# Second attention's gate sums and y on GpSimd, factors spread by a product, single waits between the first stages

**Profiler page.** One profiled execution on the slowest core, in us unless ns is written; L12 is line 12 of the kernel. 1 busy time (PEld: TensorE's weight loads), 2 busy tenths in 40 slices (PEclk: granted clock), 3 DMA queues, 4 the chain that ended last, 5 costly groups with the idle time before them and its releaser, 6 DMA issues.

```text
span 981.0 us, 16793 instructions
## 1 busy us (share of the span) xinstructions
PE 902.3 (92%) x5228; PEld 762.1 (78%) x5228; DVE 498.1 (51%) x1279; ACT 447.2 (46%) x1146; POOL 191.5 (20%) x246
## 2 busy tenths in 40 slices
PE   7899989899959999999999999999989898979896
PEld 4777777777747788888888888888988787969775
DVE  4787888888838634221131122112155676575762
ACT  3787777777835323211020111011145565656662
POOL 3445454444330000000000000000015142150300
PEclk9999999999979999999999999999989898989987
DMA  8655565655301132300000000000001111112111
GB/s 202 150 137 155 133 156 134 153 136 149 82 25 43 49 123 86 87 1 1 1 1 1 0 1 1 1 1 1 1 1 49 35 31 44 50 46 70 43 59 64
DMA packets 94852, 61.31 MB, mean 62 GB/s; under 512 B 68288, under 2 KB 76720, under 8 KB 94800
## 3 DMA queue, kind: packets, MB, share of 16 engines
q1 hardware_dynamic: 93600, 60.33, 23.4%
q10 hardware_dynamic: 1200, 0.30, 0.1%
HBM read 41.53 MB, written 4.92 MB: 47 GB/s over the span
## 4 chain that ended last, share of the span: by engine, by line
PE 83%; issue 7%; DVE 4%; ACT 3%; DMA 2%; POOL 1%; SPq 0%; POOLq 0%; DVEq 0%; ACTq 0%
PE slot L830 11%; PE slot L831 11%; PE slot L832 11%; PE ptp L874 8%; PE ptp L830 7%; PE ptp L832 7%; PE ptp L831 7%; PE O L904 6%; PE slot L854 5%; PE slot L855 4%; PE slot L955 2%; PE ptp L888 1%; PE slot L858 1%; PE slot L996 1%; PE slot L960 1%
## 5 line engine op out<-in xcount | busy, mean ns | idle before, releaser
L1621 DVE SCALAR_TENSOR_TENSOR hlo<-ptp,hhi 128x512 fp32r<-128x512 f32 (+1 forms) x80 | 51.0, 638 | 282.6 <-ACT hhi L1312 282.6
L1312 ACT ACTIVATE hhi<-ptp 128x512 fp32r<-128x512 f32 (+1 forms) x80 | 44.4, 555 | 324.4 <-PE ptp L832 324.4
L1172 ACT ACTIVATE Pb<-biased,row_min 64x576 f32<-64x576 f32 (+4 forms) x240 | 144.8, 603 | 94.3 <-DVE row_min L1420 92.5
L874 PE MATMUL ptp<-identf,Pb 128*128 128x128 f32 (+1 forms) x720 | 115.1, 269 | 43.4 <-issue 41.8
L1431 DVE TENSOR_TENSOR PTlo<-ptp,PThi 128x320 fp32r<-128x320 f32 (+4 forms) x240 | 116.2, 485 | 20.3 <-ACT PThi L1185 16.3
L874 PEld LDWEIGHTS ptp<-identf,Pb 128*128 128x128 f32 (+1 forms) x720 | 72.8, 142 | 64.1 <-issue 58.4
L830 PE MATMUL slot<-hhi,w2hi 128*128 128x512 f32 (+1 forms) x320 | 117.9, 368 | 0.3 <-DVE hlo L1621 0.3
L832 PE MATMUL ptp<-uhi,w1lo 128*128 128x512 f32 (+1 forms) x320 | 117.7, 368 | 0.0
L832 PE MATMUL slot<-hhi,w2lo 128*128 128x512 f32 (+1 forms) x320 | 117.7, 368 | 0.0
L830 PE MATMUL ptp<-uhi,w1hi 128*128 128x512 f32 (+1 forms) x320 | 117.7, 368 | 0.0
L831 PE MATMUL ptp<-ulo,w1hi 128*128 128x512 f32 (+1 forms) x320 | 117.7, 368 | 0.0
(11 more groups left out here) (165 smaller groups left out, 1781.6 us busy)
## 6 DMA issues: line engine op xcount, KB each, us to landing
KX<-QK SPq DMA_DIRECT2D x48, 288.0 KB, 4.0
ncum<-neg_cum SPq DMA_DIRECT2D x32, 288.0 KB, 3.9
norm<-factors SPq DMA_DIRECT2D x48, 144.0 KB, 3.0
qkn<-in_q SPq DMA_DIRECT2D x32, 128.0 KB, 3.1
vn<-in_v SPq DMA_DIRECT2D x32, 128.0 KB, 3.0
w1raw<-in_moe_w_ch SPq DMA_DIRECT2D x16, 256.0 KB, 2.9
w2raw<-in_moe_w_ch SPq DMA_DIRECT2D x16, 256.0 KB, 3.1
out<-osb SPq DMA_DIRECT2D x16, 256.0 KB, 2.0
```

What stands on the lines that cost most here:

```text
L874: last = pe.transpose(ptp[n % 2][:, j * w:(j + 1) * w], Pb[i][0:w, j * P:(j + 1) * P], identf[0:w, 0:w])
L1172: act.activation(Pb[i][0:w, 0:n], biased[0:w, m % 2, 0:n], ACT.Exp, bias=row_min[0:w, m % 10:m % 10 + 1], scale=-1.0, accum_out=row_sum[u] ...
L1621: dve.scalar_tensor_tensor(out=hlo[f % 2][:, 0:n], in0=hidden_bank(c, f), scalar=0.0, in1=hhi[f % 2][:, 0:n], op0=ALU.max, op1=ALU.subtrac ...
```

**Timings so far.**

| | before |
|---|---|
| median time | 979.53 us |
| profiled execution: time / span | 983.14 us / 981.0 us |
| PE busy | 902.3 us (92%) |
| DVE, ACT, POOL busy | 498.1, 447.2, 191.5 us |
| mean granted TensorE clock | 0.965 of full speed |
| chain that ended last | PE 83%, issue 7%, DVE 4%, ACT 3%, DMA 2%, POOL 1% |

**Task.**

```
def _attn_ref(q, k, v, s):                      # q, k, v: 4 x 8 x 576 x 64
    scores = scale * np.matmul(q, k.transpose(0, 1, 3, 2))
    cum = np.cumsum(np.maximum(s, 0.0), axis=-1)
    bias = -(cum[:, :, :, None] - cum[:, :, None, :])
    scores = np.where(causal, -1000000000.0, scores + np.minimum(bias, 0.0))
    attn = np.exp(scores - np.max(scores, axis=-1, keepdims=True))
    attn = attn / (np.sum(attn, axis=-1, keepdims=True) + 1e-09)
    return np.matmul(attn, v)

def _moe_ref(x, U, V, w_ch1, w_ch2):            # x: 4 x 576 x 512, w_ch1: 512 x 2048
    h = x.transpose(0, 2, 1) @ U @ V
    u = x + h.transpose(0, 2, 1)
    return u + np.maximum(u @ w_ch1, 0.0) @ w_ch2

def _moe2_ref(x, w_gate, wq, wk, wv, wo):       # four experts, head size 64
    logits = x @ w_gate
    topk = np.argpartition(-logits, 2, axis=-1)[..., :2]
    w = softmax of the two chosen logits (sum + 1e-09)
    for e in range(4):
        a = causal softmax of scale * (x @ wq[e]) @ (x @ wk[e]).T
        ye = a @ (x @ wv[e]) @ wo[e]
        out += (weight of e for the token, or 0) * ye
```

**Modification.** GpSimd now makes the gate sums and weights of the second attention stage (VectorE keeps the reciprocal) and all of y, yhi and ylo, but for the last pair. The last pair's transposed factors are split into two parts in invT2, and five products with a 0/1 matrix (sel) spread them over the partitions in PSUM; its y, yhi and ylo are made in two column parts. The barrier behind the first attention stage is replaced by single waits: U and V are prepared ahead of the last two scalings, the first batch's token tiles are transposed inside the flush, buffers are placed so that this is allowed, and the mixing products of a batch are issued as 3, 3 and 2 behind the third to fifth token tile instead of 2 behind each from the second on.

```diff
-    for i, (dst, offset) in enumerate(((xnhi, late_half[0]), (xnlo, late_half[1]), (xnhi, late_half[2]),
-                                       (xnlo, spare_at))):
+
+
+    behind = weights_at + 3 * FT * DM * 4 + 2 * DM * 4
+    for i, (dst, offset) in enumerate(((xnhi, late_half[2]), (xnlo, behind), (xnhi, late_half[0]), (xnlo, late_half[1]))):
         place["at"] = offset
         dst.append(sb(f"xn{i}", [P, NT, DM], F32R))
+    assert behind >= phase_a_end and behind + NT * DM * 4 <= late_half[3] and late_half[2] >= attention_end + 2 * 2 * NT * 2 * D * 4
     place["at"] = late_half[3]
...
+    invT2 = sb("invT2", [64, P], F32R)
+    sel = sb("sel", [64, NT, P], F32R)
...
+        MIXED = ((), (), (0, 1, 2), (3, 4, 5), (6, 7))
...
-        def barrier(e):
-
-            e.drain().then_inc(phase_done, 1)
-            e.wait_ge(phase_done, 4)
...
-            store_factors(phC, 1, 2 * B - 1)
-            load_norm(phC, 1, 2 * B - 1)
...
             bodies(pool, phA, values_a)
-            scale_rows(2 * BODIES_A - 2, 0)
-            scale_rows(2 * BODIES_A - 1, 1)
 
...
             pool.wait_ge(m_part, 2)
             pool.tensor_tensor(Vst[low, :], Vn[low, :], Vst[low, :], ALU.subtract).then_inc(m_cut, 1)
-            barrier(pool)
+            pool.wait_ge(m_cut, 1)
+            scale_rows(2 * BODIES_A - 2, 0)
+            scale_rows(2 * BODIES_A - 1, 1)
...
+            def gate_total(batch):
+
+                pool.wait_ge(gate_exped, at(1, 1, batch))
+                hold(pool)
+                pool.tensor_tensor(gw[:, 1], gw[:, 1], gw[:, 3], ALU.mult).then_inc(gate_step, 1)
+                pool.wait_ge(gate_step, at(1, GATE, batch))
+                hold(pool)
+                pool.tensor_tensor(gw[:, 0, :, 0:2], gw[:, 1, :, 0:2], gw[:, 1, :, 2:4], ALU.add).then_inc(gate_step, 1)
+                pool.wait_ge(gate_step, at(2, GATE, batch))
+                hold(pool)
+                pool.tensor_tensor(gate_sum, gw[:, 0, :, 0:1], gw[:, 0, :, 1:2], ALU.add).then_inc(gate_step, 1)
+                pool.wait_ge(gate_step, at(3, GATE, batch))
+                hold(pool)
+                pool.tensor_single_scalar(gate_sum, gate_sum, EPS, ALU.add).then_inc(gate_step, 1)
+
+            def gate_weights(batch):
+
+                pool.wait_ge(gate_step, at(5, GATE, batch))
+                hold(pool)
+                pool.tensor_tensor(gate_w[:, :, :], gw[:, 1], gate_sum.to_broadcast([P, NT, E]), ALU.mult).then_inc(gate_step, 1)
+
+            def make_y(u, pair, read=None):
+
+                pool.wait_ge(phC.o_done, at(2, 2, pair))
+                pool.wait_ge(phC.norm_in, at(32, 32, pair))
+                hold(pool)
+                pool.tensor_tensor(y[:, :], summed[u][:, :], norm[:, :], ALU.mult).then_inc(phC.scaled, 1)
+                if read is not None:
+                    pool.wait_ge(*read)
+                pool.wait_ge(phC.scaled, at(1, 1, pair))
+                hold(pool)
+                pool.tensor_copy(yhi[u][:, 0:S], y[:, :]).then_inc(y_hi, 1)
+                pool.wait_ge(y_hi, at(1, 1, pair))
+                hold(pool)
+                pool.tensor_tensor(ylo[u][:, 0:S], y[:, :], yhi[u][:, 0:S], ALU.subtract).then_inc(y_lo, 1)
...
+            def select_rows():
+
+                view = sel[:, :, :].rearrange("p t (h d) -> p t h d", d=D)
+                pool.memset(invT2[:, :].bitcast(F32), 0.0)
+                pool.memset(sel[:, :, :].bitcast(F32), 0.0).then_inc(sel_made, 1)
+                for n, off in enumerate((0, 32)):
+                    pool.wait_ge(sel_made, n + 1)
+                    pool.affine_select(out=view, in_=view, compare_op=ALU.not_equal, fill=1.0, base=-off,
+                                       pattern=[[-1, NT], [-NT, 2], [0, D]], channel_multiplier=1).then_inc(sel_made, 1)
+
+            select_rows()
...
+                    if u == 0:
+                        gate_total(d)
+                gate_weights(d)
+                if exists(d, -1):
+                    make_y(1, at(-1, 2, d))
+
+                last_out = units(phC, kind, ("OUT", NT - 1))
+                make_y(0, at(0, 2, d), (phC.filled, at(last_out[0].end, phC.per, d)) if last_out else None)
...
+        def last_norm_at(c, i):
+
+            return slot_of(c)[:, 1, i * P:(i + 1) * P] if i < NT - 1 else O[:, 0, 0:TAIL]
+
+
+        Y_PARTS = [slice(0, 2 * P), slice(2 * P, S)]
...
-        def pe_flush(pe, ph):
+        def pe_flush(pe, ph, between=lambda: None):
...
+            between()
             pe.wait_ge(ph.pt_lo, 20 * d)
             pe_first_queries(pe, ph, d, -1, ptp[0]).then_inc(ph.transposed, 1)
             pe_pv(pe, ph, d, -1, tuple(range(NT)))
...
-            pe_flush(pe, phA)
-            barrier(pe)
...
+            def first_tokens():
+
+                pe.wait_ge(phA.scaled, 2 * BODIES_A - 2)
+                for t in range(NT - 1):
+                    token_tile(0, t)
+
+            pe_flush(pe, phA, first_tokens)
+
...
+                if n == 0:
+                    pe.wait_ge(phA.o_done, 4 * BODIES_A)
...
-            for t in range(NT):
-                token_tile(0, t)
+            token_tile(0, NT - 1)
             pe.wait_ge(m_cut, 1)
+
+            pe.wait_ge(phA.pt_lo, 20 * BODIES_A + 1)
             for b in range(B):
 
 
                 for t in range(NT):
                     if b + 1 < B:
+                        if b + 1 == B - 1 and t == 0 or b + 1 == B - 2 and t == NT - 1:
+                            pe.wait_ge(phA.scaled, 2 * BODIES_A)
                         token_tile(b + 1, t)
...
-                    if b and t:
-                        for n in (2 * t - 2, 2 * t - 1):
+                    if b:
+                        for n in MIXED[t]:
                             mixed((b - 1) * 2 * DT + n)
...
             early = phC.plan["flush"][:3]
             for x, c in early:
                 wait_slot_free(pe, phC, c, 0)
+                if x[1] == 0:
+
+
+                    pe.wait_ge(sel_made, 3)
+                    pe.wait_ge(last_rows, 2)
+                    pe.wait_ge(phC.o_done, 4 * B - 1)
+                    for i in range(NT):
+                        pe.matmul(last_norm_at(c, i), sel[:, i, :], invT2[:, 0:width[i]],
+                                  start=i in (0, NT - 1), stop=i >= NT - 2).then_inc(last_norm, 1)
                 pe.wait_ge(y_lo, 2 * B - 1)
                 output_part(c, x[1], 0)
             for x, c in early:
-                pe.wait_ge(y_lo, 2 * B)
+                pe.wait_ge(y_lo, 2 * B + (x[1] >= 2))
                 output_part(c, x[1], 1).then_inc(phC.filled, c.banks)
             for x, c in phC.plan["flush"][3:]:
-                output(c, 0, x[1], B - 1)
+                wait_slot_free(pe, phC, c, 0)
+                output_part(c, x[1], 0)
...
+            between()
             act_low_part(act, ph, d, -1)
...
-            act_flush(act, phA)
-            barrier(act)
...
+            act_flush(act, phA, lambda: tokens(0, range(NT - 1)))
+            tokens(0, range(NT - 1, NT))
...
+                    if b == 0:
+
+                        act.wait_ge(phA.scaled, 2 * BODIES_A)
...
-            def scaled(d, u, count):
-
-                act.wait_ge(phC.scaled, count)
-                act.activation(yhi[u][:, 0:S], y[:, :], ACT.Copy).then_inc(y_hi, 1)
...
-                        if x[1:] == (0, 1, 3) and exists(d, -1):
-                            scaled(d, 1, at(0, 2, d))
-                        if x[1:] == (1, 1, 4):
-                            scaled(d, 0, at(1, 2, d))
...
-            scaled(0, 1, 2 * B)
+            for n, cs in enumerate(Y_PARTS):
+                act.wait_ge(phC.scaled, 2 * B + n)
+                act.activation(yhi[1][:, cs], y[:, cs], ACT.Copy).then_inc(y_hi, 1)
...
-        def dve_scale(dve, ph, d, pair):
-
-            dve.wait_ge(ph.o_done, at(2 * pair + 2, 4, d))
-            dve.wait_ge(ph.norm_in, at(32 * (pair + 1), 64, d))
-            dve.tensor_tensor(y[:, :], summed[pair % 2][:, :], norm[:, :], ALU.mult).then_inc(ph.scaled, 1)
...
+            for t in range(NT - 1):
+                token_low(0, t)
             dve_add(dve, phA, D_A, -1)
-            barrier(dve)
...
+            token_low(0, NT - 1)
+
+            dve.wait_ge(phA.o_done, 4 * D_A)
...
-                    if b and t:
-                        for n in (2 * t - 2, 2 * t - 1):
+                    if b:
+                        for n in MIXED[t]:
...
-            def gate_weights(batch):
-
-                chain = chain_of(batch, 0)
-                dve.wait_ge(gate_exped, at(1, 1, batch))
-                chain(dve.tensor_tensor(gw[:, 1], gw[:, 1], gw[:, 3], ALU.mult))
-                chain(dve.tensor_reduce(total, gw[:, 1], AX.X, ALU.add))
-                chain(dve.tensor_single_scalar(total, total, EPS, ALU.add))
-                chain(dve.reciprocal(total, total))
-                chain(dve.tensor_tensor(gate_w[:, :, :], gw[:, 1], wide(total), ALU.mult))
-
-            def y_low(u, batch):
```

(78 more changed lines are left out.)

**After the run.** The kernel now needs 0.87% less time.

The changed kernel takes 971.26 us (median of four runs, 970.38 to 972.54) against 979.84 us before (four runs, 979.01 to 980.94): a ratio of 0.9913, with a 95% interval of 0.9896 to 0.993. That is 8.6 us less, in the direction forecast, but less than half of the 18 us, and outside the range of 955.5 to 968.

What follows compares the result with a forecast made beforehand. The prediction took TensorE to set the time nearly everywhere. Seam 10, mixing 2 and end 6 us, with the second attention stage at net 0, sum to 18 us less: 961.5 us, range 955.5 to 968.

Steps and rivals of the forecast that it cites:

- The step about the barrier: Seam between the first two stages: TensorE's 9.62 us idle behind GpSimd's barrier goes, only single waits remain; 10 us less.
- The step about the mixing: Mixing behind the first seam: products issued one tile later give 2 us.
- The step about the end: End, from the store of the factors to the last products: gap shortened and faster products behind it, together 6 us less.
- the two DMAs: End: selection product needs neither DMA; TensorE's own first-half products last until about 967.5, so 2.3 us fall away.
- the clock: End: without the gap about 13 products run at the higher granted clock, 2.5 us more saved.
- a lighter VectorE and ScalarE: End, before the flush: ScalarE and VectorE lose one copy and one subtraction, 1 us.
- The step about the second attention stage: Two middle batches: ylo from GpSimd comes 1.5 to 2.5 us late, VectorE's relief gives most back; net 0.
- VectorE's relief: Second attention stage: VectorE is relieved of about 4 us per batch, giving back most of ylo's lateness.

**Why the time fell, and by half of what was forecast.**

Two terms of the forecast failed: the mixing products issued later, which were to give 2 us, cost about 2; and the new end, which was to give 6 us, gave between nothing and 3.5. The largest term, the barrier, came out as forecast.

**Main cause of the gain.** The barrier between the first attention stage and the mixing is gone, and GpSimd prepares U and V before its last two scalings and not after them. TensorE's idle 9.62 us ahead of the token transposes disappeared, and four tiles of transposes fill the flush. With the barrier and GpSimd's old order put back (and the mixing products issued as before) the kernel took 980.24 us; without the barrier, and otherwise the same, 969.5 us. That is 10.7 us, and with the barrier back the kernel was as slow as the one before (ratio 0.9995, 0.9972 to 1.0018). What the barrier, GpSimd's order and the transposes in the flush give singly is not shown: they were only put back together. In the trace of the kernel before, the last scaling ended at 286.03 us and the preparation behind it at 292.56, so by an estimate from these two times the order alone is worth up to 6.5 of the 9.62 us.

**The step about the barrier was right in kind, and in size partly by luck.** The forecast took 10 us; the runs give 10.7. In the traces, 13.2 us come from the seam, more than the idle time, because most of the token transposes left it too (24 of them took 4.71 us behind the barrier); and 2.4 us are lost again behind it, which the forecast's sum left out. Of these, 1.7 us are the clock in the mixing: with the barrier TensorE was busy there for 26.55 us at a granted clock of 1.00, without it for 28.25 us at 0.94. The two omissions nearly cancel.

**The step about the mixing had the wrong sign.** The forecast gave 2 us to the mixing products issued one tile later, without a reason. It left out that the eight products then come as 3, 3 and 2 with only two banks between them, so that TensorE waits for VectorE's addition of the first before it can issue the third. In the traced changed kernel the mixing took 35.40 us against 30.61 before; with the old spread of two behind each tile, and all else as changed, 32.27 us. TensorE's waits for VectorE's addition were 7.5 us with the new spread and 3.9 us with the old one. The kernel with the old spread took 969.5 us against 971.26, but the intervals of the two overlap, so by time alone the loss of 1.8 us is likely and not certain.

**The step about the end was too large.** The forecast took 6 us: 2.3 from the two DMAs, 2.5 from the clock, 1 from a lighter VectorE and ScalarE. The trace gives 22.68 less 17.21 = 5.5 us against a first trace of before, and 4.3 against a second one (21.51). In time it was less: with the factors sent through DRAM again the kernel took 974.74 us, 3.5 us more than the changed one, with overlapping intervals (0.9908 to 0.9957 and 0.9896 to 0.993), and with the changed end alone added to the kernel before there was no difference (ratio 1.0, 0.9981 to 1.002). One sub-term is seen to be mis-sized: the DMAs. From the start of the last attention product to the first product with the last pair it is 6.1 us before (963.61 to 969.75) and 5.3 after (954.82 to 960.16), 0.8 us less in place of 2.3. The idle 2.79 us ahead of that product are gone, but TensorE's own work in the gap grew: the selection products took 1.04 + 0.16 us, and of the nine products that were due anyway the first seven ran at the lower level (0.43 us apart), where before the last four ran at 0.23. The other two sub-terms were near the forecast: the 21 products behind the gap took 7.9 us before and 4.9 after, and the stretch ahead of it, from the last row minimum to the last attention product, 8.7 and 6.9.

**The step about the second attention stage held in its mechanism and nearly in its sum.** The forecast was that y on GpSimd comes 1.5 to 2.5 us late behind the split of x in the two middle batches, and that VectorE's relief of about 4 us a batch gives this back: net 0. TensorE did wait for ylo, 11.0 us in three batches, longest 4.2. It arrived there 3.4 to 3.8 us sooner than before (the row minimum just ahead of it went from 10.0 to 13.8 us ahead of the old trace in batch 1), since VectorE, relieved of 5.4 us in that batch (37.43 to 32.00 us busy), no longer holds the row minimum back; and it was 7.4 us ahead when the batch was through. With gates and y back on VectorE and ScalarE in the loop the waits for ylo vanish, the waits for the transposes of the probabilities rise from 14.1 to 21.6 us, and the kernel took 970.21 us against 971.26: net 1 us lost, with overlapping intervals. By the traces y on GpSimd makes the four batches 3.5 us longer (211.46 against 208.00) and the end 1.8 us shorter. So 11 us of new waiting cost about 1 us, and taking it away by moving the work back did not bring the time near the forecast.

The price of y on GpSimd is in the rows: GpSimd's product took 1.40 us, its subtraction 1.40 and its copy 0.66, where VectorE had 0.76 (1.33 and 1.34 in the two middle batches) and 0.75, and ScalarE 0.67. The forecast put the three at 3.8 us, though its own terms, two operations of 1.42 and half of one, add up to 3.55; with the pauses of 0.17 and 0.18 us between them they took 3.81. The Trainium skill, "Trainium Architecture — The Big Picture", section "The five engines, in one table", puts streaming elementwise work on GpSimd at half VectorE's speed; by that the trace agrees for the product and the subtraction (1.40 against 0.76, a factor of 1.8) and the copy is as fast as ScalarE's.

**What the sum looks like.** By the medians the barrier gives 10.7, the end 3.5, the mixing takes 1.8 and the loop 1.1: 11.3 us less, and 8.6 were measured. The price of the end accounts for most of what is open, since it is 3.5 us in one setting and nothing in the other. The ratios, each to runs of the kernel before that were taken beside it, give the end less: 0.9932 less 0.9913, or 1.9 us, with 10.6 for the barrier, and 2.5 and 1.6 taken by the mixing and the loop. That adds up to 8.4 us, but for each of the three small terms the two intervals overlap, so the close sum may be chance.

**What stays open.** Why the changed end alone is worth nothing in the kernel before is not settled; its interval leaves room for up to 1.9 us. A single run of one kernel varies by more than that term: in one set of 23 runs the kernel before took 976.66 us at a mean granted clock of 0.972 and 985.45 at 0.962. That the new end only moves the stretches at the lower level of the clock to another place would fit, as the kernel with the end alone had a mean of 0.965 in eight of its ten runs, but no run here isolates it.

**What to carry to other kernels.**

A barrier costs what its last arrival still does after the data that the next stage needs is ready: here GpSimd's preparation needed nothing of the last two scalings, and moving it ahead of them and waiting singly gave nearly all of the gain. When products are re-spread, count the buffers between producer and consumer: a group larger than the number of banks puts a round trip of several engines into each group. A new wait in the profile is not its price: 11.0 us of waiting for ylo cost about 1 us, because the same move took 7.5 us of other waiting away and shortened the end.

**What was not expected of the hardware.**

The same code in the same batch took one of two lengths, with the granted clock of its stretch. Batch 1 with gates and y on VectorE took 58.43, 58.49 and 58.49 us at 0.94 in three traces and 57.25 us at 0.97 in a fourth, in which the batch began 7 to 9 us earlier in the kernel. Between traces of one kernel three of four batches repeated within 0.1 us. Over the runs of one kernel the time goes with the mean granted clock, though not with it alone: with the factors through DRAM it was 970.67 us at 0.977 and 978.97 us at 0.965, but at 0.965 the kernel before took anything from 979.37 to 984.43 us. A term of 2 or 3 us can be plain in a trace and absent from the median.
